# Two routed expert layers: weight matrices fetched in another order, and three small pieces of work moved

## What was changed

SyncE issues the same loads in another order: in the middle of a layer w1 of expert a + 2 now goes ahead of w2 of expert a, and the last loads of the first layer already fetch all four w1 and three w2 matrices that the second layer starts with. The first w2 loads of the first layer wait for the first gather of x. The copies into `wright` for w1 of the first two tiles are made by VectorE instead of ScalarE. The y of the last tile of the first layer is copied by ScalarE into a buffer of its own, `ylast`. TensorE runs through its skipped rounds ahead of its rounds with work. Two PSUM banks are shared otherwise, so that VectorE's unused results have banks of their own.

```diff
--- before.py
+++ after.py
@@ -132,6 +132,7 @@
         hid = sb_in(moe, "hid", [P, F])
         HT = sb_in(moe, "HT", [P, F])
         ysb = sb_in(moe, "ysb", [P, DM])
+        ylast = sb_in(moe, "ylast", [P, DM])
         yT = sb_in(moe, "yT", [P, DM])
         res = sb_in(moe, "res", [P, DM])
         orow = sb_in(moe, "orow", [P, DM])
@@ -232,7 +233,8 @@
         BY_DVE = (1, 2, 4, 9, 10, 14, 15, 18, 19)
         N_DVE, N_ACT = len(BY_DVE), TURNS - len(BY_DVE)
         FIRST_ORDER = (3, 4, 5, 6, 0, 1, 2) + tuple(range(7, TURNS))
-        X_BANK, Y_BANK, HID_BANK, HT_BANK, YT_BANK, LG_BANK = 0, 1, 2, 4, 6, 7
+        X_BANK, Y_BANK, HID_BANK, HT_BANK, JUNK_BANK = 0, 1, 2, 4, 6
+        YT_BANK, LG_BANK = HT_BANK, HID_BANK
 
 
         block = ctx.enter_context(nc.Block())
@@ -445,36 +447,40 @@
 
             attention_over(sp)
             sp.wait_ge(zeroed, NT * 16)
+            sp.wait_ge(x_loaded_[0], 16)
             load_matrix(SECOND, 0, 0)
             load_matrix(SECOND, 0, 1)
-            sp.wait_ge(x_loaded_[0], 16)
+            load_matrix(FIRST, 0, 3)
             load_matrix(SECOND, 0, 2)
-            load_matrix(FIRST, 0, 3)
             sp.dma_start(wnext[:], next_w.rearrange("(o e) d -> o e d", o=1).to_broadcast([P, E + 1, DM])
                          ).then_inc(wnext_loaded, 16)
 
-            def other_experts(m):
-
-                with sp.Fori(RINGS[1], E - 1) as a:
+            def middle_experts(m):
+
+                load_first(m, RINGS[0], m, 0)
+                with sp.Fori(RINGS[1], E - 2) as a:
+                    load_first(m, a + 2, m, a - 2)
                     load_second(m, a, m, a - RINGS[1])
-                    load_first(m, a + 1, m, a - RINGS[1])
-                load_second(m, E - 1, m, E - 1 - RINGS[1])
 
             sp.wait_ge(tables_ready, 1)
-            other_experts(0)
-            load_first(1, 0, 0, E - 4)
+            middle_experts(0)
+            load_first(1, 0, 0, 4)
+            load_second(0, 6, 0, 3)
+            load_first(1, 1, 0, 5)
+            load_second(0, 7, 0, 4)
             for e in range(2):
-                load_second(1, e, 0, E - 3 + e)
-                load_first(1, e + 1, 0, E - 3 + e)
+                load_first(1, e + 2, 0, e + 6)
+                load_second(1, e, 0, e + 5)
+            load_second(1, 2, 0, 7)
 
             rest = sp.value_load(tab_n[0][0:1, 0:1], min_val=0, max_val=NSLOT - 2)
             sp.wait_ge(y_stored_[0], rest * 16 + 32)
             sp.dma_start(out, x_dram[1]).then_inc(out_filled, 16)
             sp.wait_ge(tables_ready, 2)
             sp.wait_ge(x_loaded_[1], 16)
-            load_second(1, 2, 0, E - 1)
-            load_first(1, 3, 0, E - 1)
-            other_experts(1)
+            middle_experts(1)
+            for e in (6, 7):
+                load_second(1, e, 1, e - RINGS[1])
             sp.wait_ge(out_filled, 16)
             sp.wait_ge(y_stored_[1], sp.value_load(tab_n[1][0:1, 0:1], min_val=0, max_val=NSLOT - 2) * 16 + 32)
             sp.sem_inc(settled, 1)
@@ -602,7 +608,7 @@
                         in_offset=bass.IndirectOffsetOnAxis(ap=idx_r[:], axis=0),
                         bounds_check=B * SQ - 1, oob_is_err=False).then_inc(res_loaded, 16)
 
-                def store_y(t, count):
+                def store_y(t, count, last=False):
 
                     wait(pool, y_stored, 16 * t)
                     settle()
@@ -610,7 +616,7 @@
                     pool.wait_ge(idx_ready, count)
                     pool.wait_ge(y_copied, t + 1)
                     settle()
-                    src, dst = (ysb, x_dram[1]) if m == 0 else (orow, out)
+                    src, dst = (ylast if last else ysb, x_dram[1]) if m == 0 else (orow, out)
                     nc.gpsimd.indirect_dma_start(
                         out=dst, out_offset=bass.IndirectOffsetOnAxis(ap=idx_y[:], axis=0), in_=src[:], in_offset=None,
                         bounds_check=B * SQ - 1, oob_is_err=False).then_inc(y_stored, 16)
@@ -648,7 +654,7 @@
                         step(t)
                 done = rest * (2 + m) + (1 + m)
                 if m == 0:
-                    store_y(rest + 1, done + 1)
+                    store_y(rest + 1, done + 1, last=True)
                     pool.wait_ge(y_stored, rest * 16 + 32)
                 else:
                     load_residual(rest + 1, done + 1)
@@ -930,7 +936,7 @@
                 def turn_y(t):
                     pe.wait_ge(y_copied, t + 1)
                     for c in range(DC):
-                        mm = pe.transpose(bank(YT_BANK)[:, c * P:(c + 1) * P], ysb[:, c * P:(c + 1) * P], ident[:])
+                        mm = pe.transpose(bank(YT_BANK)[:, c * P:(c + 1) * P], ylast[:, c * P:(c + 1) * P], ident[:])
                     mm.then_inc(y_turned, 1)
 
                 def next_logits():
@@ -954,10 +960,11 @@
                 rest = pe.value_load(tab_n[m][0:1, 0:1], min_val=0, max_val=NSLOT - 2)
                 turn_x(0)
                 step(0, first=True)
-                step(1)
-                with pe.Fori(2, NSLOT) as t:
-                    with pe.If(t < rest + 2):
-                        step(t)
+                skipped = (NSLOT - 2) - rest
+                with pe.Fori(1, NSLOT) as i:
+                    with pe.If(i > skipped):
+                        step(nc.s_assert_within(pe.snap(1 + ((i + rest + (17 - NSLOT)) & 15)), 1, NSLOT - 1,
+                                                skip_runtime_bounds_check_because="the branch leaves 1 to rest + 1"))
                 y_product(rest + 1)
                 if m == 0:
                     turn_y(rest + 1)
@@ -1096,12 +1103,12 @@
                     relu(t)
                     act.wait_ge(hidden_done, t + (START + 1))
                     copy_xt(t + 1)
-                    fill_right(act, nc.scalar.copy, FIRST, m, t + 1, w1_right_[m])
+                    if not isinstance(t, int):
+                        fill_right(act, nc.scalar.copy, FIRST, m, t + 1, w1_right_[m])
                     copy_hidden(t)
 
                 act.wait_ge(tables_ready, m + 1)
                 rest = act.value_load(tab_n[m][0:1, 0:1], min_val=0, max_val=NSLOT - 2)
-                fill_right(act, nc.scalar.copy, FIRST, m, 0, w1_right_[m])
                 copy_xt(0)
                 act.wait_ge(rows_ready, m + 1)
                 step(0)
@@ -1111,6 +1118,8 @@
                 relu(rest + 1)
                 copy_hidden(rest + 1)
                 if m == 0:
+                    act.wait_ge(y_done_[0], rest + (2 + START))
+                    nc.scalar.copy(ylast[:], bank(Y_BANK)).then_inc(y_copied_[0], 1)
                     act.wait_ge(y_turned, 1)
                     nc.scalar.copy(yT[:], bank(YT_BANK)).then_inc(yt_ready, 1)
                     act.wait_ge(lg_done, 1)
@@ -1278,7 +1287,7 @@
                 dve.wait_ge(y_copied_[0], t + 1)
                 for e in range(E + 1):
                     wait(dve, lrow_ready, t * (E + 1) + (e - 1) if not isinstance(t, int) or t or e > 1 else 0)
-                    nc.vector.tensor_tensor_reduce(out=bank((YT_BANK, LG_BANK)[e % 2]), in0=ysb[:], in1=wnext[:, e, :], scale=1.0, scalar=0.0,
+                    nc.vector.tensor_tensor_reduce(out=bank(JUNK_BANK + e % 2), in0=ysb[:], in1=wnext[:, e, :], scale=1.0, scalar=0.0,
                                                    op0=ALU.mult, op1=ALU.add, accum_out=lrow[:, e:e + 1]
                                                    ).then_inc(lrow_ready, 1)
                 dve.wait_ge(lrow_ready, t * (E + 1) + (E + 1))
@@ -1379,6 +1388,9 @@
                 reduce(r_tab[:], r_til[:], ALU.add)
                 link(nc.vector.tensor_copy(tab_done[m][:], r_tiles[0:1, :]))
                 nc.vector.tensor_copy(tab_grain[m][:], r_tab[0:1, :]).then_inc(tables_ready, 1)
+                dve.wait_ge(tables_ready, m + 1)
+                dve.wait_ge(x_stored, 16 * 4 * H)
+                fill_right(dve, nc.vector.tensor_copy, FIRST, m, 0, w1_right_[m])
                 if m == 0:
                     link(nc.vector.tensor_copy(slot_token[:], found))
                 link(nc.vector.tensor_scalar(r_gap[:], found, 0.5, float(OUT_OF_RANGE), ALU.is_lt, ALU.mult))
@@ -1401,11 +1413,14 @@
                         next_logits(t)
 
                 fill_right(dve, nc.vector.tensor_copy, SECOND, m, 0, w2_right_[m])
+                dve.wait_ge(hidden_done_[m], START + 1)
+                fill_right(dve, nc.vector.tensor_copy, FIRST, m, 1, w1_right_[m])
                 step(0)
                 with dve.Fori(1, NSLOT - 1) as t:
                     with dve.If(t < rest + 1):
                         step(t)
-                copy_y(m, rest + 1)
+                if m == 1:
+                    copy_y(m, rest + 1)
 
 
 _INS = ["q", "k", "v", "moe_w_gate", "moe_w1", "moe_w2", "moe2_w_skip", "moe2_w_gate", "moe2_w1", "moe2_w2"]
```

## The computation

```python
def _moe_ref(x, w_gate, w1, w2, capacity):       # 1152 tokens, D 512, E 8, F 1024
    expert_idx = np.argmax(x @ w_gate, axis=1)   # gate_w: softmax value of it
    ...
    h = np.maximum(np.einsum('ecd,edf->ecf', disp, w1), 0.0)
    y = np.einsum('ecf,efd->ecd', h, w2)
    ...                                          # out[i] = gate_w[i] * y[expert, place]
def _moe2_ref(x, w_skip, w_gate, w1, w2):
    do_compute = x @ w_skip > 0
    ...
    for e in range(E):
        mask = e_idx == e
        h = np.maximum(xc[mask] @ w1[e], 0.0)
        y[mask] = gate_w[mask, None] * (h @ w2[e])
    out[do_compute] = xc + y                     # other rows: x
```

## Where the time went without the edit

| | |
|---|---|
| median of 3 runs | 679.82 us (678.68 to 680.38) |
| the profiled execution | 677.86 us, span 676.1 us |
| TensorE (PE) busy | 585.8 us, 87% of the span |
| VectorE (DVE) busy | 308.4 us, 46% |
| ScalarE (ACT) busy | 281.8 us, 42% |
| chain that ended last | PE 80%, DVE 5%, DMA 4%, issue 3% |
| w1 loads | 64 of 512 KB, median 9.2 us from issue to landing |
| w2 loads | 64 of 512 KB, median 6.6 us |

### Its profile

One profiled execution on the slowest core, in us unless ns is written; L12 is line 12 of the kernel. 1 busy time (PEld: TensorE's weight loads), 2 busy tenths in 40 slices (PEclk: granted clock), 3 DMA queues, 4 the chain that ended last, 5 costly groups with the idle time before them and its releaser, 6 DMA issues.

```text
span 676.1 us, 11932 instructions
## 1 busy us (share of the span) xinstructions
PE 585.8 (87%) x3420; PEld 329.2 (49%) x3421; DVE 308.4 (46%) x651; ACT 281.8 (42%) x454; POOL 182.1 (27%) x166
## 2 busy tenths in 40 slices
PE   3759999999999999938999999996569846699994
PEld 3547778777777777533333333332523212233331
DVE  5326665756665666570266629555611101022222
ACT  4525565666565655324333444410045030444410
POOL 5183562618081900001111112111012202022222
PEclk9878999999999999958999999999579959799998
DMA  4786536371717160079398059670471854951111
GB/s 105 157 294 132 139 71 142 73 157 35 157 43 149 53 248 19 1 281 383 113 394 357 31 184 413 246 274 20 170 271 48 312 227 127 405 178 51 53 50 40
DMA packets 42633, 111.56 MB, mean 165 GB/s; under 512 B 16020, under 2 KB 16020, under 8 KB 41536
## 3 DMA queue, kind: packets, MB, share of 16 engines
q1 hardware_dynamic: 38528, 99.03, 45.6%
q0 software_dynamic: 4080, 12.22, 5.4%
HBM read 102.68 MB, written 12.06 MB: 170 GB/s over the span
## 4 chain that ended last, share of the span: by engine, by line
PE 80%; DVE 5%; DMA 4%; issue 3%; ACT 2%; POOL 2%; SPq 1%; DVEq 0%; ACTq 0%; POOLq 0%
PE psum L887 39%; PE psum L680 13%; PE psum L694 10%; PE psum L728 8%; PE psum L874 4%; PE psum L756 2%; DMA qraw<-in_q_dram 2%; DMA w1ring<-in_moe_w_dram 2%; ACT wright L313 1%; PE psum L740 1%; PE psum L724 1%; PE psum L852 1%; POOL KT L328 1%; PE psum L889 1%; SPq L387 1%
## 5 line engine op out<-in xcount | busy, mean ns | idle before, releaser
L887 PE MATMUL psum<-w1ring,XT 128*64 x304 | 142.7, 625 | 29.0 <-ACT wright L313 23.6
L889 PE MATMUL psum<-wright,XT 128*64 128x512 f32 x304 | 142.7, 625 | 0.0
L887 PE MATMUL psum<-w2ring,HT 128*64 x304 | 134.5, 595 | 3.2 <-DVE wright L313 3.1
L889 PE MATMUL psum<-wright,HT 128*64 128x512 f32 x304 | 134.5, 595 | 0.0
L1131 DVE TENSOR_SCALAR_CACHE_REDUCE probs<-psum 128x1152 f32<-128x1152 f32 x72 | 97.6, 1357 | 74.2 <-PE psum L680 74.2
L680 PE MATMUL psum<-KT,QT 128*128 128x384 f32 x480 | 106.5, 362 | 19.6 <-DVE KT L1238 9.8
L971 ACT ACTIVATE probs<-probs,nmax 128x1152 f32<-128x1152 f32 x72 | 90.7, 1260 | 48.0 <-DVE probs L1131 48.0
L313 ACT COPY wright<-w1ring 128x1024 f32 x76 | 74.6, 1058 | 61.1 <-DMA w1ring<-in_moe_w_dram 35.0
L680 PEld LDWEIGHTS psum<-KT,QT 128*128 128x128 f32 x480 | 84.6, 197 | 31.3 <-issue 16.6
L887 PEld LDWEIGHTS psum<-w1ring,XT 128*64 128x64 f32 x304 | 42.0, 144 | 114.9 <-issue 114.9
L694 PE MATMUL psum<-ident,probs 128*128 128x128 f32 x648 | 83.1, 277 | 3.3 <-ACT probs L971 2.8
(11 more groups left out here) (160 smaller groups left out, 563.8 us busy)
## 6 DMA issues: line engine op xcount, KB each, us to landing
w1ring<-in_moe_w_dram SPq DMA_DIRECT2D x64, 512.0 KB, 9.2
w2ring<-in_moe_w_dram SPq DMA_DIRECT2D x64, 512.0 KB, 6.6
qraw<-in_q_dram SPq DMA_DIRECT2D x30, 288.0 KB, 7.0
kraw<-in_k_dram SPq DMA_DIRECT2D x14, 576.0 KB, 7.1
V<-in_v_dram SPq DMA_DIRECT2D x8, 576.0 KB, 3.9
moe_in<-zero SPq DMA_DIRECT2D x9, 256.0 KB, 3.0
wnext<-in_next_w_dram SPq DMA_DIRECT2D x1, 2304.0 KB, 16.5
out_dram<-moe_in SPq DMA_DIRECT2D x1, 2304.0 KB, 9.7
```

What stands on the lines that cost most here:

```text
L887: pe.matmul(psum[0:GRAIN, b, :], lhs[:, c * P:c * P + GRAIN], left, start=first, stop=last, skip_group_check=True)
L889: return pe.matmul(psum[GRAIN:P, b, :], lhs[:, c * P + GRAIN:(c + 1) * P], wright[k][:, cols], start=first, stop=last, skip_group_check=True)
```

## Measured

Change in run time: -3.2%.

The changed kernel takes 657.6 us (median of 4 runs, 657.3 to 658.7) beside 679.7 us before: 22.1 us less, a ratio of 0.968 (0.967 to 0.970). The forecast was 646 us, 640 to 655.

The account below looks back on a forecast made before the run. The prediction took TensorE to bound both expert layers, with two gaps for missing weights in the second. It summed 23.6 + 4.9 + 3.2 + 3 - 1 = 33.7 us, from 679.8 to 646 us, range 640 to 655.

Parts of the forecast that it names:

- The order of the loads: Second expert layer: w1 loads issued in the order places come free go out about 27 us earlier; both gaps go, 23.6 us.
- the lower clock behind the gaps: Second layer, 76 and 342 matmuls behind the gaps: at the undisturbed stretch's pace, 4.9 us more come back.
- Skipped rounds first: TensorE's loop, between the first two tiles of each layer: skipped rounds now stand open, charged 1 us.
- The copies by VectorE: First product of each layer waits for XT behind four ScalarE weight copies; moving those saves 3 of 3.7 us.
- The last y by ScalarE: Last y waits 3.8 us for VectorE while ScalarE is idle; about 3.2 us fall away.
- The way to a slower kernel that the prediction named: w2 loads behind waiting w1 loads: three second products stall some 12 us each, about 682 us; slower given 0.03.

## Afterwards

### Why the prediction was right in direction and wrong in size

The forecast was 33.7 us less, 679.8 to 646. Measured were 22.1 us less, 657.6. What made the kernel faster is the order of the weight loads: with that order alone the kernel before took 650.4 us, 29.3 us less. What kept it from more is TensorE's loop with its skipped rounds first: with that alone the kernel before took 692.0 us, 12.2 us more, and without it the changed kernel took 648.5, 9.1 us less.

**The order of the loads: right.** The prediction read two gaps of 12.1 and 11.5 us in the second layer, in which TensorE waited for a w1 load that stood in SyncE's queue behind a w2 load waiting for a later product, and added 4.9 us for the lower clock behind the gaps, 28.5 us in all. Both gaps went, TensorE's clock over the rest of that layer rose from 0.92 to 1.00, and this stretch fell from 154.7 to 126.9 us. The change alone gave 29.3.

**Skipped rounds first: the step that failed.** The prediction saw that these rounds would stand open between the first two tiles and charged 1 us for both layers. That charge had no working behind it. There are four of these rounds in the first layer and five in the second, and in the changed kernel each took about 1.0 us on TensorE's queue (in the second layer 5.1 us for the five with the entry into the loop), with 2.0 us more from the last of them to the first matmul (what these are made of stays open); only 1.06 us of queued transpositions cover them. So TensorE stood idle for 5.3 us ahead of tile 1 in the first layer and for 6.1 us in the second. The kernel before already showed the price: four skipped rounds from 455.2 to 458.2 us, 0.75 us each, nine in both layers, so 6.8 us instead of 1. They cost nothing there because the queue issued them ahead of time, while TensorE still worked through the products given to it; after that it waited until 460.4 us for a copy of VectorE. With four more empty rounds in each layer the changed kernel took 665.7 us, 8.1 us more for eight rounds.

**The clock behind the new idle time: left out.** The prediction counted the clock for the gaps that go, not for those that come. Behind the 9.0 us stretch ahead of tile 1 of the second layer the granted clock was 0.79, and the hidden product took 9.5 us instead of 7.7 at 1.00. With the skipped rounds at the end the same product took 7.6 us at 1.00. In the changed kernel the first matmuls behind the idle time started 0.85 to 0.90 us apart, the later ones of that product 0.43 us apart. The Trainium skill, TensorE: Matmul & The Clock Gate, What's actually happening, puts an idle or cold array at 1.2 GHz, half the full clock; the trace agrees in so far as the matmuls right behind an idle time of 6.1 us come at half the pace, and that the same product, with the skipped rounds at the end and behind idle times of 1 us or less, has the full clock.

**The copies by VectorE: a little too high.** TensorE waited 3.7 us for XT, the transposed rows of x, which ScalarE copied behind four weight copies. Of these the prediction took 3; alone this part gave 2.0 us (677.4). TensorE still waits 1.8 us for XT itself.

**The last y by ScalarE: right.** The prediction said that ScalarE, which is idle then, would save 3.2 us there; alone it gave 3.1 (676.3).

**The first w2 loads behind the first gather of x: overlooked, and of either sign.** With these loads ahead of the gather again the changed kernel took 1.8 us more (659.3; the ranges overlap), since TensorE then waits 5.2 us for the gather instead of 3.2. With the skipped rounds also at the end it took 3.1 us less (648.5 to 645.4), since VectorE, which copies w2 for tile 0 before w1 for tile 1, no longer waits. So these loads and the rounds hid each other's cost in the first layer.

The four parts alone in the kernel before (order, rounds, copies, last y) sum to -29.3 + 12.2 - 2.0 - 3.1 = -22.2 us, beside -22.1 for the whole; with the 1.8 us of the w2 loads it is -24.0. The sum forecast differs from the parts by 11.2 us in the skipped rounds, 1.0 in the copies, and under 1 in each of the others. That the forecast was missed by 11.6 us is thus in the main the mis-sized term of the skipped rounds, its clock included. That the sum comes out so closely is partly luck, since the parts are not independent: taken out of the changed kernel the rounds gave back 9.1 us and not 12.2, because the late w2 loads then held tile 1 of the first layer; with those loads early the rounds cost 13.9.

The way to a slower kernel that the prediction named, products that stall because w2 loads stand behind w1 loads, did not come about: with the order alone TensorE was busy throughout from 514 to 582 us, and its waits for weights and their copies from 500 to 640 us were of 1.7 and 0.9 us.

### What to carry to other kernels

A skipped round of a loop is work for an engine's queue; here it was free where enough work was queued ahead of it, and cost about 1 us where there was not. Before moving it, read its price from the loop line's instructions, multiply by the number of rounds, and see what stands queued where it is to go; put it where the engine waits or works anyway, here at the end (657.6 to 648.5 us). And when one in-order queue feeds buffers that come free at different times, issue in the order in which they come free: 29.3 us here, with the same bytes.

### What the runs showed of the hardware that was not expected

- A taken compare-and-branch on TensorE's queue took 214 ns (median of the five that close the skipped rounds of the second layer; the branch over the body took 221, once 348), a branch not taken 76 to 83 ns, and a whole skipped round with its moves 0.75 us in the kernel before and about 1.0 in the changed one. The Trainium skill, Advanced Engine Details and Errata, Control Flow Timing, gives about 108 ns for a compare-and-branch; the trace has twice that for a taken one.
- In the changed kernel the chain of waits put a w1 load, landing at 508.9 us, ahead of the 4.5 us of "issue" before tile 1 of the second layer, which started 8.4 us after that load went out; with the skipped rounds at the end the same load went out at 501.9 us, and tile 1 started 2.5 us later, at 504.4. In the first layer the profile put the same kind of idle time, 5.3 us, down to a copy of VectorE that had ended 1.0 us before. Idle time on "issue" in a kernel with loops is a reason to look at the loop's own line.
- The gather of the second layer's first x took 5.2, 4.8, 4.7, 4.3, 4.1 and 3.8 us in six kernels in which the 2.3 MB copy into the output was still under way when it began. It took 3.6, 3.6 and 3.9 us in three in which that copy had landed.
